# First two expert steps in plain fp32: raw weights and unsplit activations, with their splits moved behind

## The diff under test

The first two steps of item 0 multiply the raw weights and the unsplit x and h, one plain fp32 product in place of three. The raw weights of these two steps are now loads 3 to 5 and are split later; the wait for their slots includes the second down product. The splits of h for these two steps are gone, the down sums of step 2 continue the plain ones, the first state is copied by ScalarE and not by VectorE, five dummy products stand behind the transposes of k in place of eight ahead of item 0, and k of chunk 1 is loaded ahead of three raw weight loads.

```diff
--- before.py
+++ after.py
@@ -65,11 +65,11 @@
 STEADY = dict(diag=(9, None), r_flat=(13, 13), k_token=15, kt_copy=(15, 16), attend=18, evict=(18, 19),
               sums=(19, 21), s_update=22, mean=22, inverse=23, newton=25, norm=27, split=28, bonus=33)
 FIRST = dict(diag=(9, None), r_flat=(None, None), k_token=19, kt_copy=(21, 21), state=22, attend=16, evict=(17, 18),
-             sums=(None, None), s_update=29, mean=18, inverse=20, newton=22, norm=24, split=25, bonus=29)
+             sums=(None, None), s_update=28, mean=18, inverse=20, newton=22, norm=24, split=25, bonus=29)
 LATER = 1
 SECOND_DIAG = 11
 
-WARM_FIRST, WARM_LEVEL, WARM_TAIL, WARM_BETWEEN = 16, 3, 0, 8
+WARM_FIRST, WARM_LEVEL, WARM_TAIL, WARM_BETWEEN = 16, 3, 0, 5
 CONSTS = C + T + NM * T // 2
 STEP_W = 2 * DM
 NSTEPS = 3 * NJ // 2
@@ -102,12 +102,14 @@
 
 
 
+NATIVE = 2
+ORDER1 = [3, 4, 5, 0, 1, 2, *range(6, NSTEPS)]
 ORDER2 = sorted(range(NSTEPS), key=free_step)
 
 EARLY_HI = {0: (0, 1, 2, 3), 17: (4,), 19: (5,)}
-EARLY_LO = {13: (0, 1, 2, 3), 28: (4,)}
+EARLY_LO = {13: (0, 1), 28: (2, 3)}
 FIRST_HI = {0: (6, 7), 1: (8, 9), 2: (10,), 5: (11, 12), 6: (13,), 7: (14, 15), 8: (16,), 9: (17,)}
-FIRST_LO = {0: (5,), 1: (6,), 2: (7,), 3: (8,), 4: (9, 10), 5: (11,), 6: (12, 13), 7: (14,), 8: (15,), 9: (16,),
+FIRST_LO = {0: (4,), 1: (5,), 2: (6,), 3: (7, 8), 4: (9, 10), 5: (11,), 6: (12, 13), 7: (14,), 8: (15,), 9: (16,),
             10: (17,)}
 
 
@@ -331,6 +333,10 @@
                 return part[:, q % 2, k]
             return part[:, :, k]
 
+        def split_h_n(i):
+
+            return i + 1 - NATIVE
+
         def h_part(i, part):
             first, wide = H_SLOT[i]
             return part[:, first:first + wide].rearrange("p a t -> p (a t)")
@@ -375,7 +381,7 @@
 
         def weight_parts(n):
 
-            s = n if n < NSTEPS else ORDER2[n - NSTEPS]
+            s = ORDER1[n] if n < NSTEPS else ORDER2[n - NSTEPS]
             return weight_tiles(w_hi, s), weight_tiles(w_lo, s), raw1[:, n % RAW_SLOTS] if n < NSTEPS else raw2[:, s]
 
         def low_part(engine, queue, n):
@@ -434,7 +440,10 @@
 
                 if s >= RAW_SLOTS:
                     wait_split(sp, s - RAW_SLOTS)
-                sp.dma_start(raw1[:, s % RAW_SLOTS], wts1[s // 3, :, s % 3].rearrange("p (a f) -> p a f", a=2))\
+                    if ORDER1[s - RAW_SLOTS] < 3:
+                        sp.wait_ge(out_done, NATIVE)
+                t, part = divmod(ORDER1[s], 3)
+                sp.dma_start(raw1[:, s % RAW_SLOTS], wts1[t, :, part].rearrange("p (a f) -> p a f", a=2))\
                   .then_inc(raw1_in[s], 16)
 
             load_r(0)
@@ -457,10 +466,8 @@
             sp.wait_ge(raw1_in[RAW_SLOTS - 2], 16)
             load_v(1)
             load_r(1)
-            for s in range(RAW_SLOTS, RAW_SLOTS + 3):
-                raw_load(s)
             load_k(1)
-            for s in range(RAW_SLOTS + 3, NSTEPS):
+            for s in range(RAW_SLOTS, NSTEPS):
                 raw_load(s)
             for q in range(1, NQ):
                 if q + 1 < NQ:
@@ -589,6 +596,7 @@
                 act.wait_ge(y_done, chunk_n(q, c))
                 if c == 0:
                     act.wait_ge(xlo_done, KD * q)
+                    act.wait_ge(val_done, NATIVE)
                 t = slice(c * C, (c + 1) * C)
                 yy = y_rows(q, c)
                 nc.scalar.activation(y3[0:ROWS, t], yy[:, KD, :], ACT.Copy)
@@ -626,6 +634,8 @@
                     square(q, c)
                 if q == 0 and k == plan(q)["state"]:
                     nc.scalar.activation(hid[:, 0, 0:1], ones[:, 0:1], ACT.Silu)
+                if q == 0 and k == plan(q)["s_update"]:
+                    first_state()
                 if k == plan(q)["bonus"] and q < NQ - 1:
                     bonus_k(q + 1)
                 if k == plan(q)["inverse"]:
@@ -633,6 +643,16 @@
                     nc.scalar.activation(square_sum, inv, ACT.Abs_reciprocal_sqrt).then_inc(root_done, 1)
                 if k in range(plan(q)["split"], plan(q)["split"] + KD):
                     split_x_hi(q, k - plan(q)["split"])
+
+            def first_state():
+
+                act.wait_ge(u_done, B)
+                act.wait_ge(pool_set, 3)
+                up = a_ps[1][:, 0:B * PAIRS * D].rearrange("p (g e) -> p g e", g=B * PAIRS)
+                both = st.rearrange("p c g e -> p (c g) e")
+                for rows in HALF:
+                    last = nc.scalar.activation(both[rows, :, rows], up[rows], ACT.Copy)
+                last.then_inc(s_upd, B)
 
             def bonus_k(q):
 
@@ -694,8 +714,10 @@
             def step(n, j):
                 i = n * NJ + j
                 act.wait_ge(gate_done, i + 1)
-                if i >= 2:
-                    act.wait_ge(hlo_done, i - 1)
+                if i >= NATIVE + 2:
+                    act.wait_ge(hlo_done, split_h_n(i - 2))
+                elif i >= 2:
+                    act.wait_ge(out_done, i - 1)
                 nc.scalar.activation(hid[:, i % 2, 0:width(n)], g_ps[:, 0:width(n)],
                                      ACT.Copy if ITEMS[n][0] else ACT.Silu).then_inc(gated_done, 1)
                 if n + 1 < NQ:
@@ -708,12 +730,13 @@
                             split_half_hi(1, k)
                         else:
                             split_item_hi(n + 1, k)
-                act.wait_ge(hid_done, i + 1)
-                free = h_freed_by(i)
-                if free is not None:
-                    act.wait_ge(out_done, free + 1)
-                nc.scalar.activation(h_part(i, h_hi), hid[:, i % 2, 0:width(n)], ACT.Copy)\
-                  .then_inc(hhi_done, 1)
+                if i >= NATIVE:
+                    act.wait_ge(hid_done, i + 1)
+                    free = h_freed_by(i)
+                    if free is not None:
+                        act.wait_ge(out_done, free + 1)
+                    nc.scalar.activation(h_part(i, h_hi), hid[:, i % 2, 0:width(n)], ACT.Copy)\
+                      .then_inc(hhi_done, 1)
                 if n + 1 < NQ:
                     attention(n + 1, place_of(n, 3 * j + 1))
                     attention(n + 1, place_of(n, 3 * j + 2))
@@ -810,20 +833,16 @@
                 dve.wait_ge(y_done, chunk_n(q, B - 1))
                 up = a_ps[1][:, 0:B * PAIRS * D].rearrange("p (g e) -> p g e", g=B * PAIRS)
                 both = st.rearrange("p c g e -> p (c g) e")
-                if q == 0:
-                    dve.wait_ge(pool_set, 3)
-                    for rows in HALF:
-                        last = nc.vector.tensor_copy(both[rows, :, rows], up[rows])
-                else:
-                    for rows in HALF:
-                        own = both[rows, :, rows]
-                        tot = block_products(C)[rows].rearrange("p (g o) -> p g o", o=1)\
-                            .broadcast_to([D, B * PAIRS, D])
-                        ins = nc.vector.tensor_tensor(own, own, tot, ALU.mult)
-                    link(ins)
-                    for rows in HALF:
-                        own = both[rows, :, rows]
-                        last = nc.vector.tensor_tensor(own, own, up[rows], ALU.add)
+                dve.wait_ge(s_upd, chunk_n(q - 1, B - 1))
+                for rows in HALF:
+                    own = both[rows, :, rows]
+                    tot = block_products(C)[rows].rearrange("p (g o) -> p g o", o=1)\
+                        .broadcast_to([D, B * PAIRS, D])
+                    ins = nc.vector.tensor_tensor(own, own, tot, ALU.mult)
+                link(ins)
+                for rows in HALF:
+                    own = both[rows, :, rows]
+                    last = nc.vector.tensor_tensor(own, own, up[rows], ALU.add)
                 last.then_inc(s_upd, B)
 
             def sum_squares(q, c):
@@ -844,7 +863,7 @@
                     copy_diag(q, B - 1)
                 for c in batches_at(q, k, "sums"):
                     sum_squares(q, c)
-                if k == plan(q)["s_update"] and q < NQ - 1:
+                if k == plan(q)["s_update"] and 0 < q < NQ - 1:
                     update_state(q)
                 if k == plan(q)["inverse"]:
                     dve.wait_ge(ms_done, q + 1)
@@ -920,9 +939,10 @@
                             split_item_lo(n + 1, k)
                 if n + 1 < NQ:
                     attention(n + 1, place_of(n, 3 * j + 1))
-                dve.wait_ge(hhi_done, i + 1)
-                nc.vector.tensor_tensor(h_part(i, h_lo), both, h_part(i, h_hi).bitcast(F32), ALU.subtract)\
-                  .then_inc(hlo_done, 1)
+                if i >= NATIVE:
+                    dve.wait_ge(hhi_done, split_h_n(i))
+                    nc.vector.tensor_tensor(h_part(i, h_lo), both, h_part(i, h_hi).bitcast(F32), ALU.subtract)\
+                      .then_inc(hlo_done, 1)
                 if n + 1 < NQ:
                     attention(n + 1, place_of(n, 3 * j + 2))
                 if 0 < n <= NQ and j == 0:
@@ -1077,6 +1097,8 @@
```

(48 more changed lines are left out.)

## What the kernel has to compute

```python
# attention, t = 0 .. S-1
cur = np.einsum('bhd,bhe->bhde', u[None] * kt, vt)
y[:, :, t] = np.einsum('bhd,bhde->bhe', rt, state + cur)
state = wt[:, :, :, None] * state + np.einsum('bhd,bhe->bhde', kt, vt)
# x = y as (tokens, 384); first expert layer
xn = x / np.sqrt(np.mean(x * x, -1, keepdims=True) + 1e-6) * rms_g
g = xn @ w_gate
x = (g / (1 + np.exp(-g)) * (xn @ w_val)) @ w_out
# second expert layer
out = ((x @ w_a) * (x @ w_b)) @ w_out2
```

## The kernel as it stood

| | before |
|---|---|
| median of 3 runs | 576.07 us (575.73 to 576.7) |
| the profiled execution, its own time | 576.13 us |
| its span in the profile | 574.3 us |
| PE busy | 553.8 us (96%) |
| VectorE (DVE) busy | 300.8 us (52%) |
| ScalarE (ACT) busy | 234.5 us (41%) |
| GpSimd (POOL) busy | 102.4 us (18%) |
| 40 to 50 us of the span: PE, DVE, ACT busy | 8.71, 8.99, 4.12 us of 10 |
| 50 to 60 us: PE, DVE, ACT busy | 9.80, 9.52, 3.64 us of 10 |
| 200 to 300 us: PE, DVE, ACT busy | 97.60, 63.36, 49.12 us of 100 |

### Its profile

One profiled execution on the slowest core, in us unless ns is written; L12 is line 12 of the kernel. 1 busy time (PEld: TensorE's weight loads), 2 busy tenths in 40 slices (PEclk: granted clock), 3 DMA queues, 4 the chain that ended last, 5 costly groups with the idle time before them and its releaser, 6 DMA issues.

```text
span 574.3 us, 13916 instructions
## 1 busy us (share of the span) xinstructions
PE 553.8 (96%) x5966; PEld 488.5 (85%) x5966; DVE 300.8 (52%) x557; ACT 234.5 (41%) x509; POOL 102.4 (18%) x132
## 2 busy tenths in 40 slices
PE   7889999999999999999999999999999999999997
PEld 7787898898989888988899998888888888888886
DVE  6989777946693769368634676312232212312211
ACT  2562864364345535552753565211232221321122
POOL 5945221540252036104300000000000000000000
PEclk9889999999999999999999999999999999999999
DMA  7562360121102110210005600000001000010001
GB/s 209 185 188 69 100 155 1 36 62 35 33 4 62 35 35 2 65 33 4 2 8 229 266 2 1 0 1 0 1 0 56 1 1 0 2 55 1 0 1 55
DMA packets 10621, 28.64 MB, mean 50 GB/s; under 512 B 1760, under 2 KB 4672, under 8 KB 9792
## 3 DMA queue, kind: packets, MB, share of 16 engines
q1 hardware_dynamic: 10160, 27.17, 15.0%
q10 hardware_dynamic: 400, 0.58, 0.4%
HBM read 24.90 MB, written 2.36 MB: 47 GB/s over the span
## 4 chain that ended last, share of the span: by engine, by line
PE 79%; DVE 12%; issue 4%; ACT 3%; POOL 1%; DVEq 0%; ACTq 0%; POOLq 0%
PE g_ps L1099 8%; PE v_ps L1099 8%; PE g_ps L1100 8%; PE g_ps L1101 8%; PE v_ps L1101 7%; PE v_ps L1100 7%; PE o_ps L1105 7%; PE o_ps L1100 4%; PE o_ps L1101 4%; PE o_ps L1099 4%; PE o_ps L1106 3%; DVE arena L758 2%; PE g_ps L1142 2%; PE a_ps L976 2%; DVE diag L778 2%
## 5 line engine op out<-in xcount | busy, mean ns | idle before, releaser
L914 DVE TENSOR_TENSOR hid<-v_ps,hid 128x256 f32<-128x256 f32 (+1 forms) x108 | 55.4, 513 | 192.4 <-PE v_ps L1101 172.8
L715 ACT ACTIVATE h_both<-hid 128x256 fp32r<-128x256 f32 (+1 forms) x108 | 52.8, 488 | 172.9 <-DVE hid L914 169.1
L1099 PE MATMUL g_ps<-x_hi,w_hi 128*128 128x256 f32 (+1 forms) x324 | 105.0, 324 | 2.7 <-ACT hid L699 2.1
L1099 PE MATMUL v_ps<-x_hi,w_hi 128*128 128x256 f32 (+1 forms) x324 | 105.2, 325 | 0.0
L1100 PE MATMUL g_ps<-x_lo,w_hi 128*128 128x256 f32 (+1 forms) x324 | 103.1, 318 | 0.0
L1100 PE MATMUL v_ps<-x_lo,w_hi 128*128 128x256 f32 (+1 forms) x324 | 103.0, 318 | 0.0
L1101 PE MATMUL g_ps<-x_hi,w_lo 128*128 128x256 f32 (+1 forms) x324 | 103.0, 318 | 0.0
L1101 PE MATMUL v_ps<-x_hi,w_lo 128*128 128x256 f32 (+1 forms) x324 | 103.0, 318 | 0.0
L699 ACT ACTIVATE hid<-g_ps 128x256 f32<-128x256 f32 (+1 forms) x108 | 49.0, 453 | 123.6 <-PE g_ps L1101 123.2
L523 POOL TENSOR_TENSOR arena<-arena 112x256 f32<-112x256 f32 x82 | 75.3, 931 | 112.8 <-PE a_ps L976 100.2
L924 DVE TENSOR_TENSOR h_both<-hid,h_both 128x256 fp32r<-128x256 f32 (+1 forms) x108 | 59.2, 548 | 46.4 <-ACT h_both L715 46.1
(11 more groups left out here) (97 smaller groups left out, 694.5 us busy)
## 6 DMA issues: line engine op xcount, KB each, us to landing
x<-wts SPq DMA_DIRECT2D x18, 384.0 KB, 3.5
arena<-wts SPq DMA_DIRECT2D x6, 1152.0 KB, 11.8
arena<-w_t SPq DMA_DIRECT2D x6, 448.0 KB, 3.9
arena<-r_t SPq DMA_DIRECT2D x12, 192.0 KB, 3.7
arena<-k_t SPq DMA_DIRECT2D x5, 448.0 KB, 4.9
arena<-v_s SPq DMA_DIRECT2D x5, 384.0 KB, 3.4
out<-x SPq DMA_DIRECT2D x4, 384.0 KB, 3.4
arena<-v_first SPq DMA_DIRECT2D x2, 384.0 KB, 4.3
```

What stands on the lines that cost most here:

```text
L715: nc.scalar.activation(h_part(i, h_hi), hid[:, i % 2, 0:width(n)], ACT.Copy)\
L914: nc.vector.tensor_tensor(both, v_ps[:, 0:width(n)], both, ALU.mult).then_inc(hid_done, 1)
L1099: nc.tensor.matmul(o, w_hi[w][:, f], hi, start=start, stop=False)
```

## Timing with the edit

The edit cost 0.89% of the run time.

The changed kernel takes 581.06 us (580.08 to 582.17, four runs) and the kernel before 576.17 us (575.73 to 576.7) beside it, a ratio of 1.0089 with an interval of 1.0072 to 1.0107.

A forecast was written before the change was run, and what follows sets the result against it. In item 0 the single order of work on VectorE and ScalarE was taken to bound the kernel, with PE waiting. Early gains are already inside the late load's delay: 576.1 + 3.8 = 579.9 us, range 577.0 to 581.8.

The forecast's parts named there:

- a raw weight load that waits for a down product: Item 0, step 2: raw load 9 waits until PE has finished the second down product, delaying the product of gate and value.
- The wait was put too high: Step 2: down product ends at 51, load takes 3.5 us; product of gate and value at about 56, 4 us later.
- everything behind step 2 would be later by the same 4 us: Behind step 2: everything, PE too, comes 4 us later and little comes back.
- What the early part gains: Entry of item 0 up to step 0: 1.5 us gained, with step 0 also waiting for ScalarE.
- four low parts: Ahead of the mean's scaling: two of the four low parts go, about 1 us.
- ScalarE's bonus product: Step 0 also waits for ScalarE's bonus product of chunk 1, which took 1.71 us; the state copy comes ahead on ScalarE.
- The dummies: Ahead of the first product: eight dummies, 3.6 us, shrink to five and move into an idle stretch.
- The two splits of h: VectorE, up to step 2: two splits of h leave it, another 1 us gained.
- What is gained ahead of the wait is kept: Ahead of load 9's wait: the early gains are already in its times; step 2 could be reached about 2.5 us sooner.
- The plain products: PE: a plain product of 256 columns costs 0.45 us against 0.35 for its three split ones, mostly hidden.

## Afterwards

### Why the prediction was right, and which steps of it missed

**The main cause, as forecast: a raw weight load that waits for a down product.** The changed kernel is slower (581.06 us for 576.17) because load 9, a raw weight load of the first layer, comes late. ScalarE makes the high part of load 9 behind step 1, ahead of the gate of step 2, and the load goes to a slot that the plain products read. The change lets it wait for the second down product, which PE does only in step 2. In the changed trace this product ended at 50.14 us, the load began at 50.22 and had landed by 53.49, and the gate ran at 54.24, so that the product of gate and value of step 2 came 9.89 us behind that of step 1, for 4.26 us before. Two runs show that it is this wait: with loads 9 and 10 waiting for the second value product instead, and the rest of the change in place, the kernel took 574.75 us (ratio to before 0.9989) and that stretch 3.68 us; with nothing but the wait added to the kernel before, it took 582.02 us (ratio 1.0106) and the stretch 9.96 us.

**The wait was put too high, by 0.7 to 1.4 us.** The forecast was an end of the down product at 51 us, 3.5 us to land, and 1.4 us for hand-overs, high part and gate, so the product of step 2 at about 56, 4 us later than before. It came at 54.64, 2.71 us later: the down product ended 0.9 us sooner, the load took 3.25 us in the chain, and the rest 1.25 us. Of this difference 0.68 us does not come from the change: this execution reached the mean that much sooner, in a stretch that varies by itself. Counted from the mean, the product of step 2 came 3.39 us later than before (25.79 us for 22.40).

**A term was missing: what step 3 to 4 loses.** The forecast said that everything behind step 2 would be later by the same 4 us and that little comes back. The lag of the changed kernel was 2.71 us at step 2, 2.33 at step 3 and 3.97 at step 4. From step 3 to 4 VectorE's low parts took 0.87 us more (two for one), the diagonal copy, with GpSimd at work beside most of it, 0.72 us more, and the two 112x512 products 0.44 us more; the low part of h gave 0.39 us back. The change takes low parts away from the stretch ahead of item 0 and puts two in place of one behind step 3. With the load waiting for the value product instead, step 3 to 4 was 7.00 us with the two and 5.31 us with one of them moved behind step 1; before it was 5.26. So there the second low part, with what it pushes the other pieces into, is the cause. In the changed kernel as it is, with the stall, the same move brought only 0.45 us in that stretch and nothing in the time (581.3 us for 581.06), and the wait alone, put into the kernel before, made the stretch 0.45 us longer (5.71 for 5.26). How the 1.64 us of the changed kernel divide between the low part and the stall stays open. The forecast of 3.8 us came near 4.9 us in part by luck: a wait sized too large and a term left out made up for one another.

**What the early part gains was forecast well.** From the second product of the mean on PE to the product of step 0 it was 10.60 us before and 8.90 in the changed kernel, 1.70 us for the 1.5 forecast. Of this 1.17 us stand between that product of the mean and its scaling (2.04 us before, 0.87 after), where four low parts had been and two are left; and the first gate did wait for ScalarE's bonus product (of chunk 1), which ended at 37.30. The dummies had a larger part than the forecast gave them: in the kernel before the chain runs through their 3.60 us, at a granted clock of 0.53, and the first gate product stands right behind them; the five of the changed kernel took 1.29 us at 1.00. No run takes the dummies, the state copy on ScalarE or the order of the load of k by itself. The two splits of h were worth 0.54 us to step 1 and 0.58 us from step 1 to 2 where nothing stalled (4.26 before, 3.68 with the load waiting for the value product), 1.1 us for a forecast of 1; this is read from stretches in which other pieces moved too. What is gained ahead of the wait is kept, as the forecast had it, since an earlier item 0 makes the second down product earlier as well: from the mean to step 2 the changed kernel took 25.79 us, and the kernel before with the wait alone 28.32. Of the 0.58 us from step 1 to 2 only 0.07 is kept (9.89 us for 9.96); that part the wait swallows. In the whole time about 1 us of the gain shows (581.06 us for 582.02): in these two traces the changed kernel took 1.19 us longer from step 3 to 4 and 1.08 us longer behind step 4.

**The plain products cost about what was estimated, by luck, and it is hidden only in part.** Three plain products of 256 columns take 1.29 us in the chain, 0.43 each; the three split products that one of them replaces take 0.36 (0.12 each). The estimates were 0.45 and 0.35, but the 0.45 was read from dummies of 128 columns (eight in 3.60 us) that ran at a granted clock of 0.53; at 1.00 such a dummy took 0.26 us (five in 1.29). Narrower products at the lower clock happened to give the same number. In step 0 the extra is hidden: PE then stands for 1.10 us. From 41.66 to 50.16 us the chain to the late load is PE's own order, with nine plain products in it. The six of them from 42.05 to 44.91 took 2.86 us for 2.41 of the same work before, and the three of the second down product 1.56 us for 1.33 in the kernel before with the wait alone. So the plain products made the load about 0.7 us later, an estimate from these rows that no run tests apart. The Trainium skill, "FP8 and Floating Point Precision", section "TensorE Precision Notes", has true fp32 as four passes through the array; the trace fits that roughly, with 3.6 times the time of one split product (0.43 for 0.12 us).

**The last 1.3 us do not come from the change.** From step 4 to the end the changed trace took 512.64 us for 511.31 before, and in three kernels that keep the change and do the same work from there on (loads 9 and 10 waiting for the value product, the low part moved behind step 1, or both) it was 511.27 to 511.65, one trace each. The lag grows in items 1 to 4 at pieces like PE's level products at 218.34 us, which stood still for 0.33 us with nothing that the profile shows as a cause. What stops them stays open.

### What to carry to other kernels

When weights are used straight from the buffer that they were loaded into, the slot lives until the last reader, and the loads behind it start later: write down for each slot its last reader, wait for that one and no later, and then look which engine stands in a fixed order ahead of the next load. A wait of a transfer queue costs through the engine that takes its data in the middle of its order, here ScalarE with a high part ahead of a gate. Work that is moved out of a stretch must be charged where it goes, and with it what it pushes the next pieces into: here one low part of 0.87 us was worth 1.69 us of its new stretch without the stall and 0.45 us with it.

### What the runs showed of the hardware

The granted clock fell behind the idle time. Windows of the changed kernel (stretch and its length, busy times of PE, its weight loads, VectorE, ScalarE and GpSimd, then PEclk, DMA share, GB/s):

```profile
48.00:54.70 6.70, 2.14 (x70) 1.59 (x68) 0.56 (x2) 1.11 (x2) 1.24 (x2) 0.82 0.51 172
54.70:59.20 4.50, 4.45 (x79) 4.19 (x80) 4.50 (x10) 1.54 (x3) 1.49 (x2) 0.51 0.16 23
```

PE had been idle for 4.6 us, and the next 4.5 us went at 0.51, the 1.2 GHz level, each split product taking 0.21 us for 0.12. It cost nothing in that stretch: VectorE was busy for all 4.50 us, and step 2 to 3 was 5.42 us for 5.80 before. Whether it costs something from step 3 to 4 no run shows.

VectorE's diagonal copy (four pieces of 32x256) is slower beside GpSimd. Between steps 3 and 4 it took 1.53 us with 0.61 us of GpSimd work inside it (kernel before) and 1.49 us with 0.66 (changed kernel with the loads waiting for the value product and a low part moved behind step 1), 1.93 us with 1.18 (only the loads' wait changed so), and 2.25 and 2.36 us with 1.87 and 1.95 (the changed kernel, and it with only the low part moved). The overlap alone does not set it: at 120.17 us of the changed kernel it took 1.95 us with 1.72 of GpSimd work inside. The Trainium skill, "SBUF — State Buffer", section "Who interferes with whom", says that such a copy can take the ports shared with GpSimd, each then blocking the other for a whole instruction; the longer overlaps agree with it in direction (1.93 to 2.36 us for 1.49 and 1.53), and no trace has the four pieces wholly without GpSimd.

The stretch ahead of item 0 varies by itself: the changed kernel and the three made from it are the same program up to the mean, and took 28.20 (wait and low part both altered), 28.85 (changed kernel), 30.65 (wait alone altered) and 30.70 us (low part alone altered) in their traces, with a granted clock of 1.00 throughout in the first two, 0.84 and 0.82 from 10 to 20 us in the third, and 0.69 from 25 to 30 us in the fourth. That spread of 2.5 us is larger than the gain of 1.70 us at the entry of item 0, so that gain is read from stretches inside a trace and not from single times.
